# A third plane for the recurrence, the router's weights as the stationary side, and bf16 terms for the order

## What was changed

In attention the buffer of a has a third plane in front, minus the imaginary part, which ScalarE writes after a is scaled. The step product multiplies by an address pattern that goes back by one plane, and one addition over 96 elements takes the place of a subtraction and an addition over 48 each. The slots of the scaling of a move, and two temporary buffers now lie in those of the scaled q and k. In the router the nine weight columns are the stationary operand and 512 tokens are moving; VectorE copies the transposed logits out of PSUM and TensorE turns them back. The terms of the order are compared and multiplied from bf16, and ScalarE writes one of the planes.

```diff
-    MAG2_SLOT, NORM_SLOT, SCALE_SLOTS, NORMALISE_SLOTS = 0, 4, (6, 8, 10, 12, 14), (15, 17, 19, 21)
+    MAG2_SLOT, NORM_SLOT, SCALE_SLOTS, NORMALISE_SLOTS = 0, 4, (6, 8, 10, 12, 14), (15, 16, 17, 19)
...
+                def minus_imaginary(s):
+                    act.wait_ge(s_an, g * NP + s + 1)
+                    nc.scalar.mul(A[:, s % AB, 0], A[:, s % AB, 2], -1.0).then_inc(s_mi, 1)
...
                 squares(0)
                 roots(0)
+                minus_imaginary(0)
                 squares(1)
...
                         copy_transposes(s - 2)
+                    if s + 1 < NP:
+                        minus_imaginary(s + 1)
                     if s + 2 < NP:
                         squares(s + 2)
...
-                    dve.wait_ge(s_dve, made["u"])
+                    dve.wait_ge(s_mi, g * NP + s + 1)
...
-                        nc.vector.tensor_tensor(product, last.unsqueeze(1).broadcast_to([P, 2, 2, D]),
-                                                a[:, :, l].unsqueeze(2).broadcast_to([P, 2, 2, D]), ALU.mult).then_inc(s_dve, 1)
+                        turns = bass.AP(tensor=at.tensor, offset=at.offset, ap=[at.ap[0], [-W, 2], [W, 2], at.ap[-1]])
+                        nc.vector.tensor_tensor(product, last.unsqueeze(2).broadcast_to([P, 2, 2, D]), turns,
+                                                ALU.mult).then_inc(s_dve, 1)
...
-                        nc.vector.tensor_tensor(now[:, 0], product[:, 0, 0], product[:, 1, 1], ALU.subtract)
                         if l < PIECE - 1:
-                            nc.vector.tensor_tensor(now[:, 1], product[:, 0, 1], product[:, 1, 0], ALU.add).then_inc(s_dve, 1)
+                            nc.vector.tensor_tensor(now, product[:, 0], product[:, 1], ALU.add).then_inc(s_dve, 1)
...
-                if n:
-
-                    pe.wait_ge(s_ev, n * KD)
+                if 1 <= n <= XG:
+
+                    if n >= 2:
+                        pe.wait_ge(s_ltc, n - 1)
+                    for k in range(KD):
+                        pe.wait_ge(s_ev, (n - 1) * KD + k + 1)
+                        ins = nc.tensor.matmul(psLT, w[:, k], xT[:, (n - 1) % 2, k], start=(k == 0), stop=(k == KD - 1))
+                    ins.then_inc(s_lt, 1)
+                if n >= 2:
+                    pe.wait_ge(s_ltc, n - 1)
                     for i in range(XT):
-                        for k in range(KD):
-                            ins = nc.tensor.matmul(psL[:, (n - 1) * XT + i], xT[:, (n - 1) % 2, k, i * P:(i + 1) * P], w[:, k],
-                                                   start=(k == 0), stop=(k == KD - 1))
+                        ins = nc.tensor.transpose(psL[:, (n - 2) * XT + i], LT[:, n % 2, i * P:(i + 1) * P], ident[:E1, :E1])
                     ins.then_inc(s_lg, 1)
...
+                if c == SPLITS - 1:
+                    act.wait_ge(s_here, 1)
+                    nc.scalar.activation(tiled[:, :, 0], here, ACT.Copy, scale=own_row[:, 0:1]).then_inc(s_rows, 1)
...
+            for n in range(XG):
+                dve.wait_ge(s_lt, n + 1)
+                if n >= 2:
+                    dve.wait_ge(s_lg, n - 1)
+                nc.vector.tensor_copy(LT[:, n % 2], psLT).then_inc(s_ltc, 1)
...
-            nc.vector.tensor_tensor(here, row[:, 0:NS].unsqueeze(1).broadcast_to([P, NT, NS]),
-                                    tile_of.unsqueeze(2).broadcast_to([P, NT, NS]), ALU.is_equal).then_inc(s_dve, 1)
-            dve.wait_ge(s_dve, steps(1))
-            nc.vector.tensor_scalar(tiled[:, :, 0], here, own_row[:, 0:1], None, ALU.mult)
-            nc.vector.tensor_scalar(back, row[:, 0:NT], float(-NT), None, ALU.add).then_inc(s_dve, 1)
-            dve.wait_ge(s_dve, steps(1))
-            nc.vector.tensor_tensor(tiled[:, :, 1], here, back.unsqueeze(2).broadcast_to([P, NT, NS]), ALU.mult)
+            nc.vector.tensor_tensor(here, row_b[:, 0:NS].unsqueeze(1).broadcast_to([P, NT, NS]),
+                                    tile_of.unsqueeze(2).broadcast_to([P, NT, NS]), ALU.is_equal).then_inc(s_here, 1)
+            dve.wait_ge(s_here, 1)
+            nc.vector.tensor_tensor(tiled[:, :, 1], here, back_b.unsqueeze(2).broadcast_to([P, NT, NS]), ALU.mult)
             for n in range(3):
                 part = slice(n * NT // 3, (n + 1) * NT // 3)
-                nc.vector.tensor_tensor(placed[:, part], row.unsqueeze(1).broadcast_to([P, NT // 3, TILE]),
+                nc.vector.tensor_tensor(placed[:, part], row_b.unsqueeze(1).broadcast_to([P, NT // 3, TILE]),
```

More of the change, by code:

```diff
@@ L58, in attention @@
     xv = x_dram.rearrange("(b c t) n -> c t b n", b=B, t=CHUNK)
-    A = mem("a", 2 * AB * W).rearrange("p (c a w) -> p c a w", c=2, a=AB)
+    A = mem("a", 3 * AB * W).rearrange("p (a c w) -> p a c w", c=3, a=AB)
     Q, K = (mem(n, 2 * W).rearrange("p (a w) -> p a w", a=2) for n in ("q", "k"))
@@ L64, in attention @@
     ks = mem("k_scaled", 2 * PIECE * D2).rearrange("p (a l c d) -> p a l c d", a=2, l=PIECE, c=2)
+    q_place, k_place = (t.rearrange("p a l c d -> p (a l c d)")[:CHUNK] for t in (qs, ks))
     temps = mem("elementwise", 10 * W)
@@ L68, in attention @@
     csq = mem("cumulative_squares", PIECE * D2)
-    product = mem("step_product", 2 * D2).rearrange("p (m c d) -> p m c d", m=2, c=2)
+    product = mem("step_product", 2 * D2).rearrange("p (k c d) -> p k c d", k=2, c=2)
     QT = mem("q_transposed", NH * S)[:D2].rearrange("p (h c l) -> p h c l", h=NH, c=NC)
@@ L82, in attention @@
     high, low, swap = parts
-    AT = mem("scores_masked", NH * CHUNK)[:CHUNK].rearrange("p (u h t) -> p u h t", u=NQ, h=QUAD)
-    KB = mem("k_by_time", NH * D2)[:CHUNK].rearrange("p (u h d) -> p u h d", u=NQ, h=QUAD)
+    AT = q_place[:, 0:NH * CHUNK].rearrange("p (u h t) -> p u h t", u=NQ, h=QUAD)
+    KB = k_place[:, 0:NH * D2].rearrange("p (u h d) -> p u h d", u=NQ, h=QUAD)
     xo = mem("x_out", NH * D)[:CHUNK].rearrange("p (b n) -> p b n", b=BG)
@@ L110, in attention @@
     s_scale = sem("scale_ready")
+    s_an = sem("a_normalised")
+    s_mi = sem("minus_imaginary_ready")
     s_cum = sem("cumulative_ready")
@@ L137, in attention @@
     s_count = sem("under_smallest_counted")
-    DVE_STEPS = NP * (6 + 2 * PIECE - 1) + 2 * (NC - 1)
-    MAG2_SLOT, NORM_SLOT, SCALE_SLOTS, NORMALISE_SLOTS = 0, 4, (6, 8, 10, 12, 14), (15, 17, 19, 21)
+    DVE_STEPS = NP * (5 + 2 * PIECE - 1) + 2 * (NC - 1)
+    MAG2_SLOT, NORM_SLOT, SCALE_SLOTS, NORMALISE_SLOTS = 0, 4, (6, 8, 10, 12, 14), (15, 16, 17, 19)
     NORMALISE, SCALE = len(NORMALISE_SLOTS), len(SCALE_SLOTS)
@@ L190, in load_a @@
                     for c, src in enumerate((arv, aiv)):
-                        sp.dma_start(A[:, c, s % AB], src[bass.ds(g * P, P), s * W:(s + 1) * W]).then_inc(s_aload[s % AB], 16)
+                        sp.dma_start(A[:, s % AB, 1 + c], src[bass.ds(g * P, P), s * W:(s + 1) * W]).then_inc(s_aload[s % AB], 16)
                 def load_kq(s):
@@ L220, in squares @@
                     act.wait_ge(s_m2, g * NP + s + START)
-                    nc.scalar.activation(squared, A[:, :, s % AB], ACT.Square).then_inc(s_asq, 1)
+                    nc.scalar.activation(squared, A[:, s % AB, 1:3], ACT.Square).then_inc(s_asq, 1)
                 def roots(s):
@@ L333, in normalise @@
                         dve.wait_ge(s_scale, g * NP + s + 1 + START)
-                        nc.vector.tensor_tensor(A[:, :, s % AB], A[:, :, s % AB], u.unsqueeze(1).broadcast_to([P, 2, W]),
-                                                ALU.mult).then_inc(s_dve, 1)
+                        nc.vector.tensor_tensor(A[:, s % AB, 1:3], A[:, s % AB, 1:3], u.unsqueeze(1).broadcast_to([P, 2, W]),
+                                                ALU.mult).then_inc(s_an, 1)
+                        return
                     made["u"] = steps(1)
@@ L354, in scale_kq @@
                         else:
+                            dve.wait_ge(s_y, g * 2 * NC + START)
                             dve.wait_ge(s_tr, g * (TR - 1) + START)
@@ L385, in cumulate @@
                 def cumulate(s):
-                    a = A[:, :, s % AB].rearrange("p c (l d) -> p c l d", d=D)
-                    dve.wait_ge(s_dve, made["u"])
+                    dve.wait_ge(s_mi, g * NP + s + 1)
                     for l in range(PIECE):
                         now = cum[:, s % 2, l]
+                        at = A[:, s % AB, 1, l * D:(l + 1) * D]
                         if s == 0 and l == 0:
-                            nc.vector.tensor_copy(now, a[:, :, 0]).then_inc(s_dve, 1)
+                            nc.vector.tensor_copy(now, A[:, s % AB, 1:3, 0:D]).then_inc(s_dve, 1)
                             ready = steps(1)
@@ L410, in cumulate @@
                         else:
-                            nc.vector.tensor_tensor(now[:, 1], product[:, 0, 1], product[:, 1, 0], ALU.add).then_inc(s_cum, 1)
+                            nc.vector.tensor_tensor(now, product[:, 0], product[:, 1], ALU.add).then_inc(s_cum, 1)
```

(28 more changed lines are left out.)

## The program it belongs to

```python
# q, k, v, a_re, a_im: 4 x 8 x 768 x 48, fp32
mag = np.sqrt(a_re * a_re + a_im * a_im)
scale = np.minimum(mag, 0.999) / (mag + 1e-06)
a_re_n, a_im_n = (a_re * scale, a_im * scale)
for t in range(S):
    new_re = ar * S_re - ai * S_im
    new_im = ar * S_im + ai * S_re
    S_re, S_im = (new_re + kv, new_im)
    y[:, :, t] = np.einsum('bhd,bhde->bhe', q[:, :, t], S_re)
...
do_compute = x @ w_skip > 0            # x: 3072 x 384
logits = xc @ w_gate                   # w_gate: 384 x 8
e_idx = np.argmax(logits, axis=1)
h = np.maximum(xc[mask] @ w1[e], 0.0)
y[mask] = gate_w[mask, None] * (h @ w2[e])
...
h = x @ w_in
return np.maximum(0.01 * h, h) @ w_out
```

## Where the time went without the edit

| what | measured |
|---|---|
| profiled execution, its own time | 1164.93 us |
| span of its profile | 1163.3 us, mean granted TensorE clock 0.868 |
| busy: PE / DVE / ACT / POOL | 75% / 55% / 40% / 6% of the span |
| a step product on VectorE, 128x192 (L400) | 190 of them, 356 ns each |
| second 128x48 row of a step (L405, L407) | 204 and 200 ns each |
| ScalarE, 128x576 and 128x1152 (L228 and L221) | 0.68 and 1.16 us |
| first piece: a scaled (L334), first copy (L392), first magnitude (L314) | start at 14.17, 15.56 and 15.69 us |
| router on TensorE | 524.08 us to 560.39 us; L868 x72 is 14.5 us, L876 x144 is 23.3 us |
| granted clock in 524.00 to 529.20, 532.20 to 536.20, 543.00 to 553.20 us | 0.50, 1.00, 0.50 |

### Its profile

The page is one execution under the profiler, slowest core; times in us unless marked ns, Lnnn a source line. Parts: engine busy times, 40 slices in busy tenths (PEclk is TensorE's granted clock), DMA queues, the critical chain, the costliest instruction groups (busy, mean ns, idle before and its releaser), DMA issues. The chain is left out here.

```text
span 1163.3 us, 16645 instructions
## 1 busy us (share of the span) xinstructions
PE 874.1 (75%) x5712; PEld 786.0 (68%) x5712; DVE 641.0 (55%) x1387; ACT 464.7 (40%) x811; POOL 72.0 (6%) x95
## 2 busy tenths in 40 slices
PE   0223389980232499969379999499999999999998
PEld 0213389970221399969379999478888888888887
DVE  5999945437999934520666677444333333333333
ACT  5665543215576432313235565233333233333322
POOL 1000000010000000000023342200000000000000
PEclk9766589995656699986579999789999999999999
DMA  3221121121121001229077662200100001000000
GB/s 103 80 81 62 33 90 43 42 64 41 45 78 61 21 22 43 62 56 347 7 258 242 228 228 101 79 28 1 55 1 30 25 1 55 1 28 1 28 1 28
DMA packets 43320, 81.36 MB, mean 70 GB/s; under 512 B 6978, under 2 KB 26714, under 8 KB 42976
## 3 DMA queue, kind: packets, MB, share of 16 engines
q1 hardware_dynamic: 36192, 64.71, 16.5%
q0 software_dynamic: 3712, 10.81, 3.3%
q10 hardware_dynamic: 3328, 4.72, 1.5%
HBM read 68.19 MB, written 12.91 MB: 70 GB/s over the span
## 5 line engine op out<-in xcount | busy, mean ns | idle before, releaser
L498 PE MATMUL banks<-attention 128*96 128x128 f32 x384 | 83.1, 410 | 226.5 <-ACT attention L261 138.1
L498 PEld LDWEIGHTS banks<-attention 128*96 128x96 f32 x384 | 73.0, 197 | 236.3 <-ACT attention L261 146.9
L1417 PE MATMUL banks<-dense_xT,w_even 128*128 128x512 f32 x864 | 215.1, 394 | 1.4 <-DVE dense_xT L1316 1.4
L1430 PE MATMUL banks<-dense_hT,w_out_split 128*128 128x512 f32 x864 | 211.6, 389 | 0.0
L1339 DVE TENSOR_TENSOR leaky<-low,banks 128x512 f32<-128x512 f32 x96 | 66.0, 687 | 256.7 <-ACT low L1379 256.7
L1417 PEld LDWEIGHTS banks<-dense_xT,w_even 128*128 128x128 f32 x864 | 162.4, 190 | 35.3 <-DVE dense_xT L1316 1.8
L1430 PEld LDWEIGHTS banks<-dense_hT,w_out_split 128*128 128x128 f32 x864 | 162.0, 188 | 34.6 <-DVE dense_hT L1342 0.8
L1379 ACT ACTIVATE low<-banks 128x512 f32<-128x512 f32 x96 | 57.4, 598 | 271.9 <-PE banks L1417 271.9
L549 PE MATMUL banks<-attention 96*96 96x96 f32 x512 | 85.9, 249 | 0.2
L551 PE MATMUL banks<-attention 96*96 96x96 f32 x512 | 85.2, 248 | 0.0
L400 DVE TENSOR_TENSOR attention<-attention 128x192 f32<-128x192 f32 x190 | 67.5, 356 | 5.8
(11 more groups left out here) (175 smaller groups left out, 1404.7 us busy)
## 6 DMA issues: line engine op xcount, KB each, us to landing
w_raw_even<-in_moe_w SPq DMA_DIRECT2D x8, 1536.0 KB, 6.9
w_raw_odd<-in_moe_w SPq DMA_DIRECT2D x8, 1536.0 KB, 9.3
attention<-in_a_re SPq DMA_DIRECT2D x16, 288.0 KB, 2.9
attention<-in_a_im SPq DMA_DIRECT2D x16, 288.0 KB, 3.3
attention<-in_v POOLq DMA_DIRECT2D x16, 288.0 KB, 4.9
attention<-in_k SPq DMA_DIRECT2D x16, 288.0 KB, 3.8
attention<-in_q SPq DMA_DIRECT2D x16, 288.0 KB, 4.2
x_rows<-attention ACTq DMA_DIRECT2D x16, 288.0 KB, 2.6
```

The costliest lines, as they stand in the source:

```text
L498: ins = nc.tensor.transpose(psT[n % 4][:D2, i * P:(i + 1) * P], tile[:, (j % NB) * TPB + i].rearrange("p c d -> p (c d)"), ident)
L1417: ins = nc.tensor.matmul(psH[g % 3], W_in[:, a, k, f * P:(f + 1) * P], xT[:, n % 2, b, k], start=(k == 0 and (a, b) == SPLIT[0]), stop=(k ...
L1430: ins = nc.tensor.matmul(psO[m], W_out[:, a, f, m * P:(m + 1) * P], hT[:, g % HR, b], start=(f == 0 and (a, b) == SPLIT[0]), stop=(f == KF ...
```

## Measured

Change in run time: -1.7%.

The changed kernel takes 1148.54 us (median of 4 runs, 1146.03 to 1151.03) beside 1167.53 us for the kernel before (4 runs, 1166.52 to 1171.56): 19.0 us less, a ratio of 0.9829 with a 95% interval of 0.9801 to 0.9857. That is clear of the noise, and a gain of a little under 2%. The profiled execution took 1148.65 us; its span is 1147.0 us, 16.3 us under that of before.

The account below looks back on a forecast made before the run. Attention's pieces were taken as bound by VectorE, the router by TensorE, at half clock for much of its time. Gains of 8.5 (attention), 6 (router) and 1 us (order) summed to 15.5, giving 1151 us; range 1144 to 1161 us.

Parts of the forecast that it names:

- the three places: Attention, router and order, lying one after another before the dense stage: claimed gains of 8.5, 6 and 1 us.
- That the parts add up: Whole kernel: the three parts lie one after another, so their gains sum to 15.5 us; the dense stage only moves.
- 15 us from 190 shorter steps: Attention on VectorE: 0.13 us goes, the longer addition costs 0.05 more; 190 steps at 0.08 us give 15 us.
- 3 for waits: Attention: ScalarE writes the new plane before squaring; a wait of 0.25 us at a piece's start, 3 us in all.
- 3.5 for the first pieces: Attention: the first piece of either group has no cover and loses 1.75 us, 3.5 us together.
- 36.3 us before, 30.5 after, 6 gained: Router on TensorE: products, transposes, turning back and serial end sum to 30.5 us, if wide products keep the clock up.
- the 0.43 and 15.5 us that were put down: Router: a product of 512 columns takes about 0.43 us at full clock, 36 of them 15.5 us.
- The strongest way to the other side: Router: clock stays at half with nine stationary columns; stage about 52 us, 15 longer, kernel about 1172 us; slower 0.06.
- 1 us from a plane that leaves VectorE, none from bf16: Order: one plane (0.70 us) and a small row leave VectorE, 1 us gained; broadcast comparisons no faster in bf16.

## Review

### Why the prediction was right, and where its sizes were off

The forecast was 1151 us, 15.5 us less, in a range of 1144 to 1161; 1148.54 us was measured, 19.0 us less. The direction and the three places were right. That attention would give more than the router was not borne out: made alone, the router's part gave 10.9 us and attention's 7.5, with intervals that overlap. The main causes of the outcome are two: the router, where TensorE's clock no longer fell once it had risen (7.1 us between the two first profiles, 10.9 us in the median when that part was made alone), and the step of attention's running product on VectorE (8 us at attention's end).

*That the parts add up* was right. Attention's part alone took 1161.46 us and the router's alone 1158.05 beside 1168.94 for the kernel before: 7.5 and 10.9, together 18.4, and the order's 0.8 from the traces, which was not made alone, makes 19.2, where the whole change gave 19.0. So close a fit is in part luck, as the intervals of the two are 3.0 to 12.3 us and 8.5 to 14.0 us.

*Attention: 15 us from 190 shorter steps, less 3 for waits and 3.5 for the first pieces, 8.5 in all.* All three sizes held. A bare step went from 0.75 to 0.69 us, 0.06 less and not the 0.08 forecast, and the addition over 96 elements took 0.26 us where 0.25 was forecast; but steps with other work between their operations gained more. With no wait left, a piece of 12 steps took 16.01 us where it took 16.91, 0.075 us a step, which makes 14 us of 190. The wait at a piece's start measured 0.26 us, 3.1 us for twelve, and the first piece of the first group waited 0.75 + 0.84 = 1.6 us, which makes 3.2 for two. Both costs came from ScalarE: with ScalarE's squares put ahead of the new plane, and nothing else changed, VectorE's wait for the squares vanished from every piece, the 0.75 us for the plane stayed, attention ended 5.5 us earlier and the kernel took 1143.92 us. Over the profiles at hand attention's last store came at 513.3 to 514.6 us with the old form (four profiles, mean 513.8) and at 505.2 to 506.5 with that of the change (three, mean 505.8): 8.0 us, for 8.5 forecast.

*Router: 36.3 us before, 30.5 after, 6 gained, if wide products keep the clock up.* The condition held, the clock was 1.00 from 521.20 us on, and the stage took 29.3 us, and 30.2 and 30.7 us in the profiles of two other kernels with the new orientation. One term of that sum does not follow from its rows: from 0.4 us for 192 columns at half clock, 512 columns at full would take 0.53 us in proportion, 19 us for 36 products, and not the 0.43 and 15.5 us that were put down. Measured were 2.74 us for six, 0.46 each, 16.4 us in all; so the figure came near what was measured, but its working would have left a gain of 2 us. The step that was mis-sized is the other side: the 36.3 us of one execution was taken as the old stage's time. It is not one number. The same stage took 39.5 us in a second profile of the kernel before, and 39.6 and 26.9 us in two profiles of the kernel with attention's part alone, as the clock fell early or hardly at all. That also makes the gain larger in the medians than between the first two profiles, whose execution of before was, with 1164.93 us, quicker than all four of its runs timed beside the changed kernel.

*The strongest way to the other side*, a clock at half with only nine stationary columns, did not come about: in all three profiles with that orientation the products of 512 columns took 2.74 us for six once the clock had risen.

*That the new orientation as such gains* was never claimed, and the runs show that it does not. With the old products widened with zeros from 9 to 128 moving columns, 144 of them behind the same weight loads, the stage took 26.9 us, 2.4 less than with the new orientation, and that kernel gained 13.6 us in the median (ratio 0.988, interval 0.9854 to 0.9905). What gains is a clock that stays up: in these runs it stayed at 1.00 once it had risen in all four profiles with 128 or 512 moving columns, and with nine in none of four to the end of the stage.

*Order: 1 us from a plane that leaves VectorE, none from bf16.* Right on both counts: 6.47 us became 5.65, and comparisons of 912 elements took 1.11 us from either type. The 0.8 us is read from the traces.

### What to carry to other kernels

Where TensorE is busy all the time and the same instruction still takes nearly twice as long in places, look at the granted clock by stretch before counting instructions; here widening small products with zeros gave more, made alone, than turning them round (13.6 and 10.9 us; every run of the first was faster than every run of the second). A single profile of a stage whose clock wavers is one draw: take a second one before its duration goes into a sum. When an engine that has time to spare is given one more piece of work, look at what stands behind it in that engine's own order; here two lines of ScalarE's program in the other order were worth 4.6 us (medians of 1148.54 and 1143.92 us, with no overlap of the runs).

### What the runs showed of the hardware that was not expected

A TensorE that the profile shows as fully busy still lost its clock. In the kernel with attention's part alone, profiled twice, nine-column products and transposes filled 17.10 us of a stretch of 17.10 at a granted clock of 0.52 in one execution, and 17.30 of 17.30 at 1.00 in the other; in both, TensorE had been idle for 11 to 12 us and then done 24 transposes. With 128 or 512 columns moving, the clock did not fall again in the router's stage in any of the four profiles. Why it falls, and which of the two an execution gets, these runs do not explain. The Trainium skill, "TensorE: Matmul & The Clock Gate", part 1, section "What's actually happening", calls the number of products that run at the lower clock while TensorE warms up run-variable for one and the same kernel. The two profiles vary there too, with 4.21 and 5.25 us for the first 24 transposes; most of the 12.6 us between their stages, however, comes from the falls behind that.

A product that moves 128 columns behind a weight load of 128 costs almost what one that moves nine does: 2.84 against 2.74 us for 24 at full clock.
